# Last stage: block products that accumulate on copied PSUM banks, slopes that lag, and the last group's slopes moved into the second pass

## The diff under test

- The order of products is P1, P2, P3, P6, P4, P5, P7. P6 is accumulated by TensorE on P1's bank once ScalarE has copied P1 out (the bank then holds U2), and P7 on the same bank once U2 is copied out (U3). VectorE's additions for U2 and U3 are gone; ScalarE makes three copies a round. P1's bank and those of P4 and P5 alternate between two sets; all eight banks are used.
- Rectifications and slopes run up to two rounds and more behind the additions; those of a group's last two rounds run in the next group.
- The last group is stored without its slopes. In the second pass ScalarE and VectorE rectify and slope its tiles on the loaded rows (rectify_out, slope_out), two steps ahead of their use, before GpSimd sums them.
- The sums of y's blocks for groups 1 to 7 are made by GpSimd (sums_y).
- The last three chunks of w_out are split behind the last group, before it was two.
- Some loads and stores of SyncE change their order accordingly.

```diff
 P1, P2, P6, P7, P4, P5, P3 = range(7)
+ORDER = (P1, P2, P3, P6, P4, P5, P7)
...
-        ps_pp = pb("ps_p", [P, 7, DM], c=pd)
-        ps_p = [ps_pp[:, i, 0:TH] for i in range(7)]
-        ps_idle = pb("ps_idle", [P, DM], c=pd)[:]
+        ps_pp = pb("ps_p", [P, 8, DM], c=pd)
+        ps_idle = ps_pp[:, 7, :]
         pd.close()
...
+        def ps_block(product, c):
+
+            bank = {P2: 2, P3: 3, P4: 4 + c % 2 * 2, P5: 5 + c % 2 * 2}.get(product, c % 2)
+            return ps_pp[:, bank, 0:TH]
...
-            def store_acts(g, c):
+            def store_acts(g, c, done=None):
                 for h in (1, 0):
-                    wait_apart(sp, acts_made[h], g * NP + c + 1)
+                    wait_apart(sp, (acts_made if done is None else done)[h], g * NP + c + 1)
                     sp.dma_start(acts[bass.ds(g, 1)].rearrange("a p (h f) t -> (a p) h f t", h=2)[:, h, c, :],
                                  gb[c % 4][:, h, :]).then_inc(acts_stored[h][c % 4], 16)
...
-            with sp.Fori(0, B - 1) as g:
+            sp.wait_ge(b_lo_ready, 7)
+            load_y(1, range(QB))
+            for c in range(NP - 2):
+                store_acts(0, c)
+            with sp.Fori(1, B - 1) as g:
                 wait_apart(sp, b_lo_ready, 7 * g + 7)
-                for c in range(NP):
-                    if c < QB:
-                        load_y(g + 1, (c,))
+                load_y(g + 1, range(QB))
             for i in range(4):
                 for h in range(2):
@@ -632,6 +643,8 @@
             sp.wait_ge(b_lo_ready, 7 * B)
             for h in range(2):
                 load_acts(0, 0, h)
+            for c in range(NP - 2, NP):
+                store_acts(B - 2, c)
             for c in range(NP):
                 if c + 2 < NP:
                     sp.wait_ge(wo_lo_ready, 4 * c + 4)
...
+                store_acts(B - 1, c, (c12_ready, c2_ready))
+            sp.wait_ge(wo_lo_ready, 4 * NP)
+            for j in (2, 3):
+                for h in range(2):
+                    load_acts(0, j, h)
...
+            def sums_y(g):
+
+                b11, b12, b21, b22 = yT[:, 0:2, 0:TH], yT[:, 0:2, TH:TB], yT[:, 2:4, 0:TH], yT[:, 2:4, TH:TB]
+                wait_apart(pool, yT_ready, 2 * g + 2)
+                pool.tensor_tensor(tT[:, 0], b12, b11, ALU.subtract).then_inc(t_ready, 1)
+                pool.tensor_tensor(tT[:, 2], b22, b12, ALU.subtract).then_inc(t_ready, 1)
+                wait_apart(pool, t_ready, 4 * g + 1)
+                pool.tensor_tensor(tT[:, 1], b22, tT[:, 0], ALU.subtract).then_inc(t_ready, 1)
+                wait_apart(pool, t_ready, 4 * g + 3)
+                pool.tensor_tensor(tT[:, 3], b21, tT[:, 1], ALU.subtract).then_inc(t_ready, 1)
+
+            with pool.Fori(1, B) as g:
+                sums_y(g)
...
-            with pool.Fori(1, B) as b:
+            with pool.Fori(1, B - 1) as b:
                 for j in range(4):
                     sums_in(4 * b + j, j, 32 * b + 32)
+            for j in range(4):
+                pool.wait_ge(sloped, 8 * j + 8)
+                sums_in(4 * (B - 1) + j, j, 32 * B)
             for j in range(2):
+                pool.wait_ge(sloped, 32 + 8 * j + 8)
                 sums_in(4 * B + j, j, 32 * B + 256)
...
-            def copy_p1(g, c):
+            def copy_first(g, c, product):
 
                 n = NP * g + c
-                act.wait_ge(product_ready[P1], n + 1)
-                if not (isinstance(n, int) and n == 0):
-                    act.wait_ge(u2_ready, n)
-                act.activation(part[0][:], ps_p[P1], ACT.Copy).then_inc(p1_copied, 1)
+                again = not (isinstance(n, int) and n == 0)
+                act.wait_ge(product_ready[product], n + 1)
+                if product == P1:
+                    if again:
+                        act.wait_ge(c11_ready, n)
+                    act.activation(part[0][:], ps_block(P1, c), ACT.Copy).then_inc(p1_copied, 1)
+                elif product == P6:
+                    if again:
+                        act.wait_ge(u4_ready, n)
+                    act.activation(part[1][:], ps_block(P6, c), ACT.Copy).then_inc(u2_copied, 1)
+                else:
+                    if again:
+                        act.wait_ge(c2_ready, n)
+                    act.activation(part[2][:], ps_block(P7, c), ACT.Copy).then_inc(u3_copied, 1)
 
             def rectify(g, c, h):
 
                 n = NP * g + c
-                act.wait_ge((c12_ready, c22_ready)[h], n + 1)
+                act.wait_ge((c12_ready, c2_ready)[h], n + 1)
                 if not (isinstance(n, int) and n == 0):
                     act.wait_ge(acts_made[h], n)
-                act.activation(neg[:, h, :], gb[c % 4][:, h, :], ACT.Relu, scale=-1.0).then_inc(neg_made[h], 1)
-                act.activation(gb[c % 4][:, h, :], gb[c % 4][:, h, :], ACT.Relu).then_inc(pos_made[h], 1)
+                act.activation(neg[:, h, :], gb[c % 4][:, h, :], ACT.Relu, scale=-1.0).then_inc(rectified[h], 1)
+                act.activation(gb[c % 4][:, h, :], gb[c % 4][:, h, :], ACT.Relu).then_inc(rectified[h], 1)
...
+                elif isinstance(s, int) and s >= 4 * (B - 1):
+                    act.wait_ge(sloped, 8 * (s - 4 * (B - 1)) + 8)
...
+            early = {2: ((0, 1),), 3: ((1, 0),), 4: ((3, 1),), 5: ((4, 1),), 6: ((5, 1),)}
+            late = {2: ((0, 0), (1, 1)), 3: ((2, 1), (2, 0)), 4: ((3, 0),), 5: ((4, 0),), 6: ((5, 0),)}
...
             def group(g):
+                begun = not (isinstance(g, int) and g == 0)
                 for c in range(NP):
-                    copy_p1(g, c)
-                    if c:
-                        if c < NP - 1:
-                            for h in (1, 0):
-                                rectify(g, c - 1, h)
-                    elif not (isinstance(g, int) and g == 0):
-                        for h in (1, 0):
-                            rectify(g - 1, NP - 1, h)
-                for product in (P1, P2, P6):
-                    high(g + 1, product)
-                rectify(g, NP - 2, 1)
-                for product in (P7, P4):
-                    high(g + 1, product)
-                rectify(g, NP - 2, 0)
-                for product in (P5, P3):
-                    high(g + 1, product)
-
-            for product in range(7):
+                    copy_first(g, c, P1)
+                    if c == 0 and begun:
+                        high(g, P7)
+                    if c < 2 and begun:
+                        rectify(g - 1, NP - 2 + c, 1)
+                    for k, h in early.get(c, ()):
+                        rectify(g, k, h)
+                    if c == NP - 1:
+                        high(g + 1, P1)
+                        high(g + 1, P2)
+                    copy_first(g, c, P6)
+                    if c < 2 and begun:
+                        rectify(g - 1, NP - 2 + c, 0)
+                    for k, h in late.get(c, ()):
+                        rectify(g, k, h)
+                    if c == NP - 1:
+                        high(g + 1, P3)
+                        high(g + 1, P6)
+                        high(g + 1, P4)
+                    copy_first(g, c, P7)
+                high(g + 1, P5)
...
             act.wait_ge(gate_ready, 1)
             for c in range(NP):
-                copy_p1(B - 1, c)
+                copy_first(B - 1, c, P1)
                 if c == 0:
-                    for h in (1, 0):
-                        rectify(B - 2, NP - 1, h)
+                    high(B - 1, P7)
+                if c < 2:
+                    rectify(B - 2, NP - 2 + c, 1)
                 elif c < NP - 1:
-                    out_high(c - 1)
-                    for h in (1, 0):
-                        rectify(B - 1, c - 1, h)
-                if c == 5:
+                    out_high(c - 2)
+                if c == NP - 1:
+                    acts_high(0, 0, P2, 32)
+                copy_first(B - 1, c, P6)
+                if c < 2:
+                    rectify(B - 2, NP - 2 + c, 0)
+                elif c == 5:
                     acts_high(0, 0, P1, 32)
-            for product in range(1, 7):
+                elif c == NP - 1:
+                    acts_high(0, 0, P6, 32)
+                    acts_high(0, 0, P7, 32)
+                copy_first(B - 1, c, P7)
+            for product in (P4, P5, P3):
                 acts_high(0, 0, product, 32)
-            out_high(NP - 2)
-            for h in (1, 0):
-                rectify(B - 1, NP - 2, h)
-            out_high(NP - 1)
+            for c in range(NP - 3, NP):
+                out_high(c)
             for product in range(2):
                 acts_high(1, 1, product, 32)
-            for h in (1, 0):
-                rectify(B - 1, NP - 1, h)
+
+            def rectify_out(s, j, h, t0):
+
+                f0 = 8 * (s - 4 * (B - 1)) + 8
+                act.wait_ge(g_loaded[j], 32 * B + (256 if s >= 4 * B else 0))
+                if s > 4 * (B - 1):
```

(220 more changed lines are left out.)

9 lines of the change are left out of this document (2 added, 7 removed).

## The program it belongs to

```python
# moe2: x is (4608, 512), w_in (512, 2048), w_out (2048, 512), alpha (2048,)
h = x @ w_in
g = np.maximum(h, 0.0) + alpha * np.minimum(h, 0.0)
return (g @ w_out).astype(np.float32)
```

## Where the time went without the edit

| what | us |
|---|---|
| median of 3 runs | 1369.02 (1368.45 to 1369.81) |
| the profiled execution's own time | 1370.24 |
| its span in the trace | 1368.4 |
| PE busy, whole span | 1311.2 (96%) |
| DVE busy, whole span | 952.5 (70%) |
| ACT busy, whole span | 646.9 (47%) |
| POOL busy, whole span | 396.0 (29%) |
| first pass: first to last start of its matmuls | 632.2 to 1013.6 |
| second pass: first to last start of its matmuls | 1013.7 to 1363.6 |

### Profiler output for the unedited kernel

The page is one execution under the profiler, slowest core; times in us unless marked ns, Lnnn a source line. Parts: engine busy times, 40 slices in busy tenths (PEclk is TensorE's granted clock), DMA queues, the critical chain, the costliest instruction groups (busy, mean ns, idle before and its releaser), DMA issues.

```text
span 1368.4 us, 27077 instructions
## 1 busy us (share of the span) xinstructions
PE 1311.2 (96%) x9044; PEld 1194.1 (87%) x9045; DVE 952.5 (70%) x1493; ACT 646.9 (47%) x1106; POOL 396.0 (29%) x396
## 2 busy tenths in 40 slices
PE   8999899999989999997999999999877999999998
PEld 7888688888878888886999999999877999999998
DVE  7899842225554443538999999999998676776765
ACT  6887521113333231334545555555554444544443
POOL 3564121121221121223000000000275656555553
PEclk9999999999999999998999999999988999999999
DMA  8884461116475425422343234333446434344451
GB/s 276 277 288 153 162 213 43 41 38 209 152 229 185 138 100 199 132 74 81 124 140 123 104 123 144 117 113 123 150 126 212 141 112 153 123 121 139 134 111 32
DMA packets 148203, 193.51 MB, mean 141 GB/s; under 512 B 25536, under 2 KB 98240, under 8 KB 147648
## 3 DMA queue, kind: packets, MB, share of 16 engines
q1 hardware_dynamic: 140896, 172.41, 38.8%
q0 software_dynamic: 6112, 19.93, 4.2%
q10 hardware_dynamic: 1152, 0.66, 0.2%
HBM read 125.07 MB, written 67.37 MB: 141 GB/s over the span
## 4 chain that ended last, share of the span: by engine, by line
PE 76%; DVE 15%; issue 4%; POOL 1%; ACT 1%; DMA 1%; DVEq 1%; ACTq 0%; SPq 0%; POOLq 0%
PE ps_p L404 13%; PE ps_p L406 13%; PE ps_p L405 13%; PE ps_h L404 5%; PE ps_h L406 5%; PE ps_h L405 5%; PE ps_y L404 5%; PE ps_y L406 5%; PE ps_y L405 5%; PE ps_hT L1894 2%; DVE gb L1584 2%; DVE b_lo L1558 1%; DVE a L1335 1%; PE ps_xT L1888 1%; DVE gb L1564 1%
## 5 line engine op out<-in xcount | busy, mean ns | idle before, releaser
L404 PE MATMUL ps_p<-b_hi,w_hi 128*128 128x272 f32 x896 | 266.6, 298 | 26.8 <-DVE b_lo L1558 18.5
L404 PE MATMUL ps_p<-w_hi,a_hi 128*128 128x256 f32 x952 | 268.5, 282 | 9.8 <-DVE a_lo L1576 9.8
L406 PE MATMUL ps_p<-w_hi,a_lo 128*128 128x256 f32 x952 | 268.8, 282 | 0.0
L405 PE MATMUL ps_p<-w_lo,a_hi 128*128 128x256 f32 x952 | 268.0, 282 | 0.0
L405 PE MATMUL ps_p<-b_lo,w_hi 128*128 128x272 f32 x896 | 261.5, 292 | 0.0
L406 PE MATMUL ps_p<-b_hi,w_lo 128*128 128x272 f32 x896 | 261.5, 292 | 0.0
L404 PEld LDWEIGHTS ps_p<-b_hi,w_hi 128*128 128x128 f32 x896 | 171.8, 192 | 37.5 <-DVE b_lo L1558 20.7
L404 PEld LDWEIGHTS ps_p<-w_hi,a_hi 128*128 128x128 f32 x952 | 180.8, 190 | 10.0 <-DVE a_lo L1576 10.0
L405 PEld LDWEIGHTS ps_p<-w_lo,a_hi 128*128 128x128 f32 x952 | 181.1, 190 | 0.0
L406 PEld LDWEIGHTS ps_p<-w_hi,a_lo 128*128 128x128 f32 x952 | 180.9, 190 | 0.0
L406 PEld LDWEIGHTS ps_p<-b_hi,w_lo 128*128 128x128 f32 x896 | 172.0, 192 | 0.0
(11 more groups left out here) (275 smaller groups left out, 2644.9 us busy)
## 6 DMA issues: line engine op xcount, KB each, us to landing
acts<-gb SPq DMA_DIRECT2D x128, 272.0 KB, 2.1
stage<-in_moe_w SPq DMA_DIRECT2D x32, 1024.0 KB, 5.5
gq<-acts SPq DMA_DIRECT2D x64, 512.0 KB, 4.8
xN_all<-in_xN SPq DMA_DIRECT2D x8, 1024.0 KB, 6.2
rows_x<-xrow SPq DMA_DIRECT2D x32, 256.0 KB, 2.7
out_rows<-orow SPq DMA_DIRECT2D x16, 512.0 KB, 5.3
yz<-rows_y SPq DMA_DIRECT2D x30, 256.0 KB
xs_all<-in_xT SPq DMA_DIRECT2D x7, 1024.0 KB, 6.7
```

The source lines that it names most:

```text
L404: pe.matmul(out, s_hi, m_hi, start=start, stop=False)
L405: pe.matmul(out, s_hi, m_lo, start=False, stop=False)
L406: return pe.matmul(out, s_lo, m_hi, start=False, stop=stop)
```

## On the chip

The kernel now needs 3.7% more time.

The changed kernel takes 1420.07 us (median of 4, 1418.12 to 1421.16) beside 1369.41 us for the kernel before on the same chip: 1.0368 times as long, 95% interval 1.0350 to 1.0386. It is 51 us slower, and 1341 was forecast.

A forecast was written before the change was run, and what follows sets the result against it. The prediction took VectorE to hold TensorE in the first pass, with TensorE setting the pace after the change. It summed 1369 - 24 - 9 + 5 = 1341 us, 8 in 10 between 1325 and 1359.

The forecast's parts named there:

- The accumulation takes 7.0 us of VectorE a group, and TensorE then sets the pace: First pass: VectorE loses two 0.435 us additions a round, falling from about 42.6 to about 33 us, under TensorE's 41.9.
- 381.5 - 24 - 9 = 348.5: First pass: 24 us expected back from eight groups, and 9 us from the stretch from 970 to 1010 us.
- the steady groups: First pass: 3 us a group counted on for eight groups, from a gap of 3.5 us a group.
- ScalarE is busy about 32 of 40, so it does not bound: First pass: two more copies a round bring ScalarE from 22.3 to about 32 of 40 us, so it does not bound.
- GpSimd's sums: First pass: sums of y's blocks leave VectorE, about 2.9 us a group, estimated as four operations of about 0.72 us.
- The way to slower that was named: First pass: P6 and P7 wait for ScalarE's copy behind rectifications, losing 38 us over 64 rounds: 1385 us; slower 0.07.
- I charge 5 us: Second pass: moved slopes put about 3.4 us of VectorE work on each of four 9.8 us steps; 5 us charged.
- What the last group gains from having no slopes: From 970 to 1010 us: with its slopes gone and VectorE ahead, 9 us come back, part of it clock.
- The seam between the passes: Between the passes: the 9.8 us wait for a_lo stays; three chunks of out_low replace two chunks and four slopes.

## Afterwards

### Why the prediction was wrong

**The main cause.** The changed kernel took 51 us more than the one before, where 28 less was forecast. It loses 29 us in the first pass because ScalarE, which runs its work in order, stands waiting for slopes, and behind it wait the copies that TensorE needs for P6 and P7. Giving relu(-h) a second buffer, and nothing else, took ScalarE's wait for slopes from 91.9 us to 0.4 (680 to 990 us), the first pass from 410.6 us to 352.3 and the kernel from 1420.1 to 1361.9 us. The loss in the second pass, 21 us, is the price of the moved slopes and rectifications: with them left out the kernel took 1399.1 us.

**"The accumulation takes 7.0 us of VectorE a group, and TensorE then sets the pace": right in mechanism, but not for this kernel.** VectorE's busy time in 40 us fell from 37.58 to 26.84, but the products fell too, from 296 to 247. Without the wait they were 316, and the first pass took 352.3 us where 381.5 - 24 - 9 = 348.5 was forecast. So the sum for the first pass was good to 4 us, for a kernel with one wait less; the steady groups gave about 2.6 us each, not 3 (1807 products from 680 to 910 us, before 1704).

**"ScalarE is busy about 32 of 40, so it does not bound": the step that failed.** A busy share says whether an engine has time, not whether it has it at the right moment. With one buffer of relu(-h) for each half, a rectification must wait for the slope of the round before. The change puts up to three slopes into one round, two of them behind VectorE's last addition for C12, and the rectifications that need their buffer ahead of a copy in ScalarE's order; ScalarE waited 91.9 us for slopes from 680 to 990 us. It was in the diff: the wait on acts_made was unchanged, while the lists of slopes and rectifications were new. With the same one buffer but a lag of one round in each round, the first pass took 356.2 us. How much of the wait came from the order alone, and how much from slopes that were slow beside GpSimd's sums (two took 3.76 us), was not separated. The 32 itself, 22.3 and two more copies a round, was too high: seven rounds with two more copies of 0.39 us are 5.5 us on top of 22.3, about 28, and 27.65 was measured without the wait. ScalarE had even more time than was said, and held TensorE all the same.

**The way to slower that was named** had the right place (P6 and P7 behind a copy that stands behind rectifications) and gave 1385 us, with a chance of 0.07 for slower. It priced the rectifications' own 0.65 us, not the wait in them of up to 2.9 us, and it left the second pass as it was.

**"I charge 5 us" for the moved slopes: mis-sized by four.** They and their rectifications cost 21 us. The forecast held VectorE's 3.4 us a step against its idle share. By its own numbers eight slopes scaled from 0.814 us are 3.1 us and a step 72% busy leaves 2.7 us; 3.3 us was measured. So that throughput alone would have cost little. Two things were left out. First, sums on GpSimd, high parts on ScalarE and low parts on VectorE form a loop on one buffer, which turned every 9.9 us beside TensorE's 9.8 us a step and had little to spare: with the moved work in it, it went to 14.5 us, while VectorE was busy 20.4 of 30 us. Second, ScalarE's rectifications, 4 us a step, were not counted: alone they lengthened the second pass by 9 us, the slopes alone by 16, both by 20.

**What the last group gains from having no slopes** was put, with other things, into 9 us at the end of the first pass. With the second buffer and all slopes kept in the first pass, that pass grew from 352.3 to 354.4 us only, and the kernel fell from 1361.9 to 1348.3 us. So at most 2 of the 9 us came from the move, and the move was not worth making.

**The seam between the passes** was right, in that the wait stays: TensorE's wait for the low part of the activations, 9.8 us before, is 11.3 us after.

**GpSimd's sums** were counted as 2.9 us of VectorE's time a group. Moved alone they gained 8 us in all, about 0.9 us in each steady group. With the second buffer and nothing moved the kernel took 1348.3 us with them on GpSimd and 1345.0 with them on VectorE; with one buffer and a lag of one round it took 1351.4 and 1354.8. Which is better depends on the rest of the kernel, and neither difference is far from the spread of the runs.

### What to carry to other kernels

When a wait is put on an engine that is not full, read its order of instructions: what may block ahead of the one that is waited for, and which engine's order releases that. A lag that bunches its work needs more buffers, or an order in which the release always lies most of a round back. Before work is moved to a quieter stage, measure the turn of the tightest loop there, not the idle share of its engines; here 28% of VectorE was free and the loop had little to spare. And parts of a change should be timed apart: of this one, the accumulation with the longer lag and a second buffer took 1345.0 us (0.9811 of before, 0.9795 to 0.9828), a gain that the whole change hid behind two losses.

### What the runs showed of the hardware

VectorE and GpSimd slow each other. In the changed kernel a slope of 128x544 took 0.77 us at 879.20 us with GpSimd at rest, and two took 3.76 us from 874.53 on, while GpSimd made its sums of y:

```profile
879.20 0.77 DVE L1649 SCALAR_TENSOR_TENSOR gb<-neg,less_alpha,gb 128x544 f32<-128x544 f32 x1
```

```profile
873.24 1.36 POOL L844 TENSOR_TENSOR yz<-yT 128x544 f32<-128x544 f32 x1
874.54 1.38 POOL L846 TENSOR_TENSOR yz<-yT,yz 128x544 f32<-128x544 f32 x1
876.06 1.64 POOL L848 TENSOR_TENSOR yz<-yT,yz 128x544 f32<-128x544 f32 x1
```

In the second pass slopes of 128x256 took 0.42 us each with GpSimd at rest; with all eight together, most of their time beside GpSimd's sums, the mean was 0.80 us. The Trainium skill, page "SBUF — State Buffer", section "Who interferes with whom", says that a VectorE instruction with two SBUF inputs contends with a GpSimd instruction that reads SBUF; these rows agree, since a slope reads relu(-h) and h from SBUF. That is a likely reason, not shown by a run of its own, why taking 2.9 us of sums a group off VectorE gave back only part of them, and why with the second buffer 46 us of steady groups hold 358 products with the sums on GpSimd and 371 without.

TensorE went on accumulating in a bank that ScalarE had read in between. In the kernel with the second buffer, nothing moved and the sums on VectorE (1345.0 us), where a product of 272 columns in such a bank stands beside products in fresh ones, 371 products in 46 us are 0.124 us each, with no gap. The page "PSUM — Partial Sum Buffer" of the Trainium skill, section "The four PSUM rules", says that the hardware allows a synchronised read of a partial sum in the middle of a group; the runs here agree, and show no cost to TensorE when the copy comes in time.
